# Who reads the slot table, and when: moving slot reads to SyncE and spreading small work over attention tiles

### Which function is being tuned?

```python
for t in range(S):                       # attention: B=4, H=8, S=768, D=64
    state = gamma * state + einsum(k[t], v[t])
    y[t] = scale * einsum(q[t], state)
x = y as (3072, 512)
# mixture 1 (E=8 experts, 512 -> 1024 -> 512), then mixture 2 on its result
logits = x @ w_gate + modality_bias[modality_id]      # mixture 1
e = argmax(logits); gate = softmax(logits)[e]
out[rows of e] = gate * (relu(x @ w1[e]) @ w2[e])
# mixture 2: no bias, and out is also multiplied by sigmoid(x @ w_output_gate)[e]
```

### What was edited?

Slot reads of blocks 0 to 4 move from ScalarE's program into SyncE's; blocks 2 and 3 may be read before the last scatters when the first expert already has enough rows. SyncE asks for all four last attention loads ahead of the first weights. The scatters of a chunk go out one in each tile, two chunks later, and the position chain (`place`) is cut into `weigh_chunk` and `place` in two tiles; `choose_first` moves from the third tile of chunk 4 to the first of chunk 5. The first weights' splits move towards block 0, one of them behind block 0's hidden split; VectorE makes `x_lo` of block 1. GpSimd empties the slot table after the first chunk instead of before it.

```diff
-FIRST_PARTS = ((0,), (1, 2), (3,), (4, 5))
+FIRST_PARTS = ((), (), (0,), (1, 2))
+KNOWN = 4
...
 # SyncE
+            def read_slots(j):
+
+                wait(sp, meta_in, j * 16)
+                if j < 2:
+                    row = sp.value_load(t_row[0:1, j:j + 1], min_val=0, max_val=E * REGION)
+                elif j < KNOWN:
+                    known = sp.value_load(t_early[0:1, 0, j - 2:j - 1], min_val=1, max_val=2)
+                    col = sp.value_load(t_early[0:1, 1, j - 2:j - 1], min_val=2, max_val=2 * KNOWN - 1)
+                    sp.wait_ge(rows_known, known)
+                    row = sp.value_load(t_row[0:1, bass.ds(col, 1)], min_val=0, max_val=E * REGION)
+                else:
+                    sp.wait_ge(rows_known, 2)
+                    row = sp.value_load(t_row[0:1, KNOWN + j:KNOWN + j + 1], min_val=0, max_val=E * REGION)
+                sp.dma_start(meta[:, j], slots[bass.ds(row, P)]).then_inc(meta_in, 16)
+
-            last_qkv(0)
-            last_qkv(1)
+            for b in range(B):
+                last_qkv(b)
             sp.wait_ge(first_known, 1)
             chosen = sp.value_load(t_first[0:1, 0:1], min_val=0, max_val=E - 1)
-            load_first(chosen, 0)
-            load_first(chosen, 1)
-            last_qkv(2)
-            load_first(chosen, 2)
-            last_qkv(3)
-            for ch in range(3, NCH):
+            for ch in range(STAGES):
                 load_first(chosen, ch)
+            sp.wait_ge(early_slots, EARLY * 16)
+            read_slots(0)
+            read_slots(1)
+            for ch in range(STAGES, NCH):
+                load_first(chosen, ch)
+            for j in range(2, KNOWN + 1):
+                read_slots(j)
...
 # ScalarE
-                        if b == 2:
-                            act.wait_ge(early_slots, EARLY * 16)
-                            read_slots(0)
...
-                    if m == 0:
+                    if m == 0 and not known:
                         read_slots(j + 4)
                     split_h(j)
+                    if m == 0 and known:
+                        first_part(NCH - 1)
...
-                    read_slots(1)
                     split_x(0)
                     keep_x(C - 1, B - 2)
+                    first_part(3)
                     keep_xT(C - 1, B - 1)
-                    first_part(NCH - 2)
                     keep_x(C - 1, B - 1)
+                    first_part(4)
                     chunk_exp(C - 1)
-                    first_part(NCH - 1)
+                    first_part(5)
+                    first_part(6)
                     relu(0)
                     split_x(1)
-                    act.wait_ge(late_slots, (NT - EARLY) * 16)
-                    read_slots(2)
-                    read_slots(3)
                     step(0)
...
 # GpSimd
             for c in range(C - 1):
                 for b in range(B):
                     decay_q(c, b)
+                    if c > 1:
+                        place_x(c - 2, [b])
+                if c == 0:
+                    empty_slots()
                 if c == 1:
                     pool.wait_ge(empty_out, 32)
-                if c > 0:
-                    place_x(c - 1, range(B))
             decay_q(C - 1, 0)
+            place_x(C - 3, range(B))
...
-                    place_x(C - 1, range(2))
-                    rest_x(1)
-                    place_x(C - 1, range(2, B))
-                    rest_h(0)
+                    place_x(C - 1, range(B))
                     for s in x_out:
                         pool.wait_ge(s, NT // 2 * 16)
+                    rest_h(0)
                     gather(2)
...
 # VectorE
                     if c > 0 and b == 2:
+                        weigh_chunk(c - 1)
+                    if c > 0 and b == 3:
                         place(c - 1)
-                        if c - 1 == PICK:
-                            choose_first()
+                    if c == PICK + 2 and b == 0:
+                        choose_first()
...
             add_bias(C - 1, B - 2)
-            rest_first(NCH - 2)
+            rest_first(3)
             add_bias(C - 1, B - 1)
             choose(C - 1)
+            rest_first(4)
+            weigh_chunk(C - 1)
             place(C - 1)
-            rest_first(NCH - 1)
+            rest_first(5)
+            dve.wait_ge(xfull_ready[0], 2)
+            v.tensor_tensor(x_lo[:], x_full[:], x_hi[:].bitcast(F32), ALU.subtract).then_inc(xlo_ready[0], 1)
+            rest_first(6)
+            rest_first(7)
...
-                v.tensor_tensor(t_row[:, 0:NB], row, over, ALU.add).then_inc(rows_known, 1)
+                dve.wait_ge(late_slots, (NT - EARLY) * 16)
+                v.tensor_tensor(t_row[:, KNOWN:KNOWN + NB], row, over, ALU.add).then_inc(rows_known, 1)
```

More of the change, by code:

```diff
@@ L128, in program @@
         f_cand = sb("f_cand", [P, E], F32)
-        f_one = sb("f_one", [P, 1], F32)
+        f_one = sb("f_one", [P, 3], F32)
+        f_late = sb("f_late", [1, 2], F32)
         f_first = sb("f_first", [P, E], F32)
@@ L142, in program @@
         meta = sb("meta", [P, NB + PAD + 1, ENTRY], I32)
-        t_row = sb("t_row", [1, NB + PAD + 1], I32)
-        t_row0 = sb("t_row0", [1, 2], I32)
+        t_row = sb("t_row", [1, KNOWN + NB + PAD + 1], I32)
+        t_early = sb("t_early", [1, 2, 2], I32)
         t_first = sb("t_first", [1, 1], I32)
@@ L668, in read_slots @@
             def read_slots(j):
[L669 to L672, removed]
+                act.wait_ge(meta_in, j * 16)
+                row = act.value_load(t_row[0:1, bass.ds(j + KNOWN, 1)], min_val=0, max_val=E * REGION)
                 act.dma_start(meta[:, at(j)].rearrange("p a n -> p (a n)"), slots[bass.ds(row, P)]).then_inc(meta_in, 16)
@@ L820, in _ @@
             nc.gpsimd.memset(state, 0.0).then_inc(state_zero, 1)
-            nc.gpsimd.memset(t_row[:, NB:], E * REGION)
+            nc.gpsimd.memset(t_row[:, KNOWN + NB:], E * REGION)
             nc.gpsimd.memset(lg[:], 0.0)
@@ L824, in _ @@
             nc.gpsimd.memset(meta[:], 0)
-            nc.gpsimd.memset(no_slots[:, :, 1:3], 0)
-            nc.gpsimd.memset(no_slots[:, :, 0], AWAY)
-            nc.gpsimd.memset(no_slots[:, :, 3], AWAY).then_inc(slots_empty, 1)
             nc.gpsimd.memset(xg[:], 0.0).then_inc(xg_zero, 1)
@@ L848, in place_x, with empty_slots @@
                         .then_inc(early_slots if k <= PICK else late_slots, 16)
[L850 to L853, removed]
+            def empty_slots():
+                nc.gpsimd.memset(no_slots[:, :, 1:3], 0)
+                nc.gpsimd.memset(no_slots[:, :, 0], AWAY)
+                nc.gpsimd.memset(no_slots[:, :, 3], AWAY).then_inc(slots_empty, 1)
+                pool.wait_ge(slots_empty, 1)
+                pool.dma_start(slots[0:E * REGION].rearrange("(p r) n -> p (r n)", p=P),
+                               no_slots.rearrange("p r n -> p (r n)")).then_inc(empty_out, 16)
+                pool.dma_start(slots[E * REGION:E * REGION + P], no_slots[:, 0]).then_inc(empty_out, 16)
             for c in range(C - 1):
@@ L1076, in choose, with weigh_chunk @@
                                 ALU.is_equal).then_inc(chunk_onehot, 1)
-            def place(k):
+            def weigh_chunk(k):
                 tiles = slice(k * B, k * B + B)
@@ L1088, in place @@
                      v.reciprocal(entries[:, tiles, 1].bitcast(F32), a_sum[:]))
+            def place(k):
+                tiles = slice(k * B, k * B + B)
                 link(v.tensor_tensor(a_cand[:], chunk_e(a_pos[:]), a_base[:].unsqueeze(1).broadcast_to(of_chunk),
@@ L1098, in choose_first @@
             def choose_first():
+                most, pick1, row = f_one[:, 0:1], f_one[:, 1:2], f_one[:, 2:3]
                 link(v.tensor_tensor(f_cnt[:], a_base[:], fix("region"), ALU.subtract))
-                link(v.tensor_reduce(f_one[:, 0:1], f_cnt[:], AXX, ALU.max))
-                link(v.tensor_scalar(f_cand[:], f_cnt[:], f_one[:, 0:1], None, ALU.is_equal))
+                link(v.tensor_reduce(most, f_cnt[:], AXX, ALU.max))
+                link(v.tensor_scalar(f_cand[:], f_cnt[:], most, None, ALU.is_equal))
@@ L1103, in choose_first @@
                 link(v.tensor_tensor(f_cand[:], f_cand[:], fix("rev"), ALU.mult))
-                link(v.tensor_reduce(f_one[:, 0:1], f_cand[:], AXX, ALU.max))
-                link(v.tensor_scalar(f_first[:], f_cand[:], f_one[:, 0:1], None, ALU.is_equal),
-                     v.tensor_scalar(t_first[:], f_one[0:1, 0:1], -1.0, float(E), ALU.mult, ALU.add))
-                link(v.tensor_tensor(f_cand[:], f_first[:], fix("region"), ALU.mult),
-                     v.tensor_scalar(f_other[:], f_first[:], -1.0, 1.0, ALU.mult, ALU.add))
@@ L1109, in choose_first @@
-                link(v.tensor_reduce(f_one[:], f_cand[:], AXX, ALU.add))
-                v.tensor_copy(t_row0[:, 0:1], f_one[0:1])
-                v.tensor_scalar(t_row0[:, 1:2], f_one[0:1], float(P), None, ALU.add).then_inc(first_known, 1)
```

(14 more changed lines are left out.)

### What did one profiled run look like?

How to read it: one execution, slowest core, us unless ns; L and a number is a source line. 1 busy time by engine, 2 the same in 40 slices (tenths; PEclk the granted TensorE clock), 3 DMA queues, 4 the chain that set the end, 5 groups by cost and what they waited for, 6 DMA issues and landing times. The chain is left out here.

```text
span 950.7 us, 18752 instructions
## 1 busy us (share of the span) xinstructions
PE 880.9 (93%) x5214; PEld 733.9 (77%) x5218; DVE 334.6 (35%) x539; ACT 314.5 (33%) x558; POOL 469.4 (49%) x465
## 2 busy tenths in 40 slices
PE   6999987689999999999999677999999999999993
PEld 4988886568888888888888545888888888888872
DVE  5777774730000033000003586046500385343400
ACT  1222233133433444343434202333333333333330
POOL 5244434444444455444445533555655666655542
PEclk9899987799999999999999877999999999999996
DMA  9677682450111043111103206134511454342200
GB/s 330 225 223 225 212 252 97 129 184 32 43 44 33 25 133 124 33 33 44 36 28 111 97 3 208 38 120 156 155 62 36 126 169 161 112 135 92 63 21 22
DMA packets 34459, 103.96 MB, mean 109 GB/s; under 512 B 10378, under 2 KB 10538, under 8 KB 31872
## 3 DMA queue, kind: packets, MB, share of 16 engines
q1 hardware_dynamic: 16416, 71.46, 24.2%
q0 software_dynamic: 10096, 25.71, 7.9%
q10 hardware_dynamic: 7920, 6.42, 2.0%
HBM read 87.39 MB, written 20.89 MB: 114 GB/s over the span
## 5 line engine op out<-in xcount | busy, mean ns | idle before, releaser
L558 PE MATMUL ps<-w_all,h_hi 128*128 (+1 forms) x864 | 280.0, 406 | 12.6 <-POOL h_lo L907 6.3
L1314 DVE CAST w_all<-stage 128x1024 f32 (+1 forms) x80 | 75.4, 942 | 492.3 <-PE ps L534 416.6
L534 PE MATMUL ps<-w_all,x_hi 128*128 (+1 forms) x864 | 245.0, 406 | 1.9 <-ACT x_hi L716 0.9
L558 PEld LDWEIGHTS ps<-w_all,h_hi 128*128 128x128 f32 x864 | 161.6, 192 | 48.0 <-issue 7.5
L534 PEld LDWEIGHTS ps<-w_all,x_hi 128*128 128x128 f32 x864 | 161.5, 192 | 37.3 <-issue 3.1
L558 PE MATMUL ps<-w_all,h_lo 128*128 (+1 forms) x432 | 172.4, 399 | 0.0
L907 POOL TENSOR_TENSOR h_lo<-h_full,h_hi 128x512 fp32r<-128x512 f32 x108 | 139.5, 1316 | 36.8 <-ACT h_hi L729 36.1
L900 POOL TENSOR_TENSOR x_lo<-x_full,x_hi 128x512 fp32r<-128x512 f32 x58 | 79.0, 1362 | 154.4 <-ACT x_full L717 154.4
L534 PE MATMUL ps<-w_all,x_lo 128*128 (+1 forms) x432 | 138.1, 401 | 3.9 <-POOL x_lo L900 3.9
L1316 DVE TENSOR_TENSOR w_all<-stage,w_all 128x1024 f32 (+1 forms) x80 | 118.9, 1486 | 10.6
L721 ACT ACTIVATE h_sb<-ps 128x1024 f32<-128x1024 f32 x54 | 55.4, 1026 | 172.2 <-PE ps L534 172.2
(11 more groups left out here) (210 smaller groups left out, 895.3 us busy)
## 6 DMA issues: line engine op xcount, KB each, us to landing
stage<-weights SPq DMA_DIRECT2D x88, 512.0 KB, 4.1
qkv_sb<-qkv SPq DMA_DIRECT2D x20, 1024.0 KB, 6.8
x_rows<-x_sb ACTq DMA_DIRECT2D x24, 256.0 KB, 5.1
qkv_sb<-qkv SPq DMA_DIRECT2D x4, 768.0 KB, 6.0
decay_sb<-decay SPq DMA_DIRECT2D x1, 774.0 KB, 8.6
xg<-y_rows,gather_idx POOLq DMA_INDIRECT x31, 3.5
meta<-slots ACTq DMA_DIRECT2D x30, 2.0 KB, 1.7
xg<-x_rows,gather_idx POOLq DMA_INDIRECT x29, 3.4
```

The costliest lines, as they stand in the source:

```text
L534: mm = pe.matmul(ps[:, H_BANK + n], x[:, k * P:(k + 1) * P], w[:, cols_at(off, k * FF + n * 512)], start=(k == 0 and first), stop=(k == KD ...
L558: mm = pe.matmul(ps[:, O_BANK], h[:, f * P:(f + 1) * P], w[:, cols_at(off, KD * FF + f * DM)], start=(f == 0 and first), stop=(f == KF - 1 ...
L1314: v.tensor_copy(w_hi[:, cols], raw).then_inc(whi_ready, 1)
```

### What were the times without the change?

| | before |
|---|---|
| median of the timed runs | 954.62 us |
| profiled execution, its own time | 952.51 us |
| its span | 950.7 us |
| granted TensorE clock, mean | 0.951 |
| TensorE (PE) busy | 880.9 us, 93% |
| GpSimd (POOL) busy | 469.4 us, 49% |
| VectorE (DVE) busy | 334.6 us, 35% |
| ScalarE (ACT) busy | 314.5 us, 33% |

### What happened to the run time?

Run time went down by 2.8%.

| | before | after |
|---|---|---|
| median of the timed runs | 953.15 us (948.77 to 955.08) | 926.19 us (923.88 to 927.95) |
| span of the profiled execution | 950.7 us | 922.1 us |
| granted TensorE clock, mean | 0.951 | 0.966 |
| TensorE (PE) busy | 880.9 us | 868.9 us |

The ratio of after to before is 0.9722, with a 95% interval of 0.9679 to 0.9765. The medians, of four runs each (the 954.62 us above are of three of them), differ by 27.0 us, the two profiled spans by 28.6 us. The direction was forecast; the size was not: 937 us with a range from 928 to 948.

What follows compares the result with a forecast made beforehand. TensorE was taken to bound the kernel, fully busy once expert blocks roll. Gains in the transition, less 2 to 3 us given back, plus about 2 us in the attention made some 17.5 us: 937 us, range 928 to 948.

Steps and rivals of the forecast that it cites:

- The transition: Last attention tiles to block 1, 145.3 to 194.1 us: some 15.5 us gained, the 2 to 3 given back included.
- given back: Later first-expert choice, slot reads queued behind four weight chunks, VectorE's tables behind two more splits: 2 to 3 us lost.
- TensorE's wait for ScalarE's split of block 0's hidden rows: Before block 1: with slot reads off ScalarE the split follows at once, and TensorE loses its 5.8 us wait.
- The small waits: Behind the split's wait: TensorE's waits for x_lo of block 1 and the gather of block 2, about 2.5 us gained.
- The low clock: Behind the transition's waits: 15 us of work at clock 0.6 to 0.7 would run near full, gaining about 5 us.
- The wait for block 0's rows: TensorE's wait for block 0's gather: about 5 us gained if SyncE's slot read lands some 5 us earlier.
- the attention's term: In the attention: evenly spread scatters and the shorter position chain should give about 2 us.
- The feared way to no gain: First weights and block 0's slots land after the attention; tables come no earlier; time stays at 953 to 958 us.

### Why was the prediction wrong in size?

**Main cause of the outcome.** The kernel became 27.0 us faster (953.15 to 926.19 us, ratio 0.9722; the profiled spans differ by 28.6 us) for two main reasons. In the transition from attention to expert blocks ScalarE no longer stands still for 12.73 us ahead of block 0's hidden split, the last 5.0 of them issuing three slot reads; TensorE waits less and keeps its clock there, and the stretch from the end of the last attention tile but one to block 1's turn of its hidden rows shrank from 48.7 to 34.2 us, 14.6 us. In the attention the scatters of a chunk no longer come in a row of four, and the chunk period fell from 23.7 to 20.1 us three times, so that the last attention tile but one ends 10.85 us earlier. The remaining 3.2 us lie behind block 1. The durations are measured; that the scatters' spread rather than the cut position chain gave the second part is read from the order of events in the traces and not shown by an undo.

**The transition came out near its forecast.** The forecast said 17.5 us in all, of it some 15.5 us in this stretch (18 of gains less 2 to 3 given back); it gave 14.6. Its terms came out as follows. TensorE's wait for ScalarE's split of block 0's hidden rows, put at 5.8 us, went from 5.83 to 0.63, 5.2 us. The small waits, put at 2.5 us, were for the low part of block 1's input, x_lo (1.79, gone; VectorE makes it now and not GpSimd), and for the gather of block 2 (0.84, gone), 2.6 us. The low clock, put at 5 us, has 5.4 us left for it once the waits are taken off. Before, the granted clock was 0.60 from 150 to 160 us, behind the wait of 5.11 us, and 0.66 from 180 to 190, behind the one of 5.83, so most of these windows ran at the lower of the two levels; after, it was 1.00 from 150 to 170 us, where no wait was over 0.8 us until 166. The Trainium skill, page TensorE: Matmul & The Clock Gate, section What's actually happening, has the array at 1.2 GHz after idle time and at 2.4 GHz when busy; this trace agrees.

**The wait for block 0's rows was half right.** Block 0's slot read was to land some 5 us earlier, so that TensorE's wait for the gathered rows would vanish (5 us); the wait went from 5.11 to 2.59 us. Measured from the end of the last attention tile but one, the read was issued 4.3 us ahead before (141.1 against 145.3) and 10.5 us ahead after (124.0 against 134.5). But before it landed in 4.4 us, and after, behind four weight chunks in SyncE's queue, in 7.0 us, so it landed 3.6 us earlier by this measure and not 5. The gather behind it took longer too. GpSimd's gather of block 0, before and after, and TensorE's first use of its rows at 150.46 and 137.09:

```profile
146.81 1.11 POOL L893 DMA_INDIRECT xg<-x_rows,gather_idx  x1 [0.84 <-POOL gather_idx L889]
```

```profile
132.32 1.28 POOL L913 DMA_INDIRECT xg<-x_rows,gather_idx  x1 [0.84 <-POOL gather_idx L909]
```

From its start to that use it took 3.65 us before and 4.77 after, 1.1 us more: 3.6 less 1.1 is the 2.5 us by which the wait shrank.

**What was given back in this stretch was 1.2 us, not 2 to 3.** The forecast set 2 to 3 us against the gain, for a later choice of the first expert, slot reads behind weight chunks and VectorE's tables behind two more weight splits. The slot read's part is in the wait above. The tables tell TensorE how many blocks there are and where each finds its weights, and TensorE reads them ahead of block 1's turn; it now waits 2.63 us there. Before, it waited 1.43 us at the same place although the tables had ended 18 us earlier (174.74 against 192.62), so only the 1.2 us more can be theirs. VectorE's timeline after, at the head of the tables, and where they end:

```profile
157.59 0.17 DVE L1185 TENSOR_SCALAR r_ei<-f_cnt 128x8 int32<-128x8 f32 x1
157.79 3.13 DVE L1186 TENSOR_SCALAR r_ei<-r_ei 128x8 int32<-128x8 int32 x1
160.96 0.17 DVE L1187 CAST f_nb<-r_ei 128x8 f32<-128x8 int32 x1
...
166.46 0.13 DVE L1220 TENSOR_SCALAR t_end<-f_ce 1x1 int32<-1x1 f32 x1
```

GpSimd's timeline after, of that moment:

```profile
156.50 1.83 POOL L858 DMA_INDIRECT slots<-entries,slot_idx  x1 [0.30 <-issue]
158.34 2.55 POOL L927 TENSOR_TENSOR h_lo<-h_full,h_hi 128x512 fp32r<-128x512 f32 x2
```

The tables end at 166.59, 0.6 us behind TensorE's last matmul ahead of the wait (165.41 + 0.60). Two delays stand behind that. The first is the one that the forecast named: between the end of the last position chain and the head of the tables there are 5.9 us after (151.48 to 157.39), filled with weight splits and x_lo, and 1.2 us before (165.38 to 166.56). The second it did not foresee: a shift of 8 numbers took 3.13 us and ended at 160.92, right as GpSimd's two subtractions ended at 160.89; the same instruction took 0.17 us in the kernel before, where GpSimd was issuing a scatter and not multiplying or subtracting. (Before, a scan in the same tables was stretched instead, to 1.95 us against 0.23 after, beside a GpSimd subtraction.) With only one of the two delays the tables would by these rows have ended before 166.01, at some 163.6 without the collision and 161.9 without the added splits, so it took both to cost the 1.2 us. These are estimates; no run removes one of them.

**The step that failed is the attention's term.** The forecast gave the evenly spread scatters and the shorter position chain about 2 us in the attention, without a row for it; the attention got 10.85 us shorter. In the kernel before, the chunks 2 to 4 each had one wait of TensorE of 1.7 us for VectorE's bias add. It followed when the row of four scatters had held GpSimd up: two of its decay multiplies then ran back to back, and VectorE's state multiply beside them took 2.6 us instead of 0.7. The granted clock was 0.83 to 0.88 in a window behind each wait, and the chunk lasted 23.7 us where four tiles without it take 20.1. The wait itself is less than half of the 3.6 us; the rest is the tile behind it at the lower clock, whose matmuls from the logits to the state update took 4.5 us (57.98 to 62.49) where those of the tile ahead took 2.8 (51.14 to 53.98). Three periods give 10.7 us. The term was there to be read in the kernel before: the three waits alone are 5.0 us, more than twice the 2 us forecast, and the period of 23.7 us stands against the 20.1 us that its first, undisturbed tiles point to.

The other pieces of the 10.85 us nearly cancel. The first count comes 1.2 us earlier (44.28 to 43.07), before any scatter; the last chunk lost 1.6 us; and 0.5 us are a wait of TensorE of 0.52 us at 140.79 that is gone. With the transition 0.9 us under its 15.5 and the 3.2 us behind block 1 that nothing forecast, the attention's 8.9 us too few make up the 11.1 us between the forecast 17.5 and the 28.6 of the two spans.

**In the last chunk the change lost a little.** From the count of chunk 3 to that of chunk 4 it takes 24.46 us before (115.42 to 139.88) and 26.02 us after (103.49 to 129.51), 1.6 us more. On VectorE the choice of the first expert stands in the way of the next tile's scores, and this is what the later choice, one of the reasons for the 2 to 3 us, did cost. TensorE's timeline before and after, where it waits for them:

```profile
122.76 1.16 PE L386 MATMUL ps<-qkv_sb 64*128 64x128 f32 x16 [1.99 <-DVE at_sb L1027]
```

```profile
121.97 1.25 PE L405 MATMUL ps<-qkv_sb 64*128 64x128 f32 x16 [3.68 <-DVE at_sb L1045]
```

VectorE's chain for that choice ran from 118.60 to 120.79 before and from 115.07 to 120.18 after; two of its small instructions took 1.82 and 1.22 us while GpSimd multiplied beside them. VectorE's and GpSimd's timelines after:

```profile
116.25 1.82 DVE L1128 TENSOR_SCALAR f_first<-f_cand,f_one 128x8 f32<-128x8 f32 x1
...
118.52 1.22 DVE L1134 SCALAR_TENSOR_TENSOR t_early<-f_late,fixed_sb 1x2 int32<-1x2 f32 x1
```

```profile
115.76 0.97 POOL L858 DMA_INDIRECT slots<-entries,slot_idx  x1 [0.30 <-issue]
116.74 1.29 POOL L847 TENSOR_TENSOR qd_sb<-qkv_sb,decay_sb 128x512 f32<-128x512 f32 x1
118.45 1.27 POOL L847 TENSOR_TENSOR qd_sb<-qkv_sb,decay_sb 128x512 f32<-128x512 f32 x1 [0.42 <-PE ps L431]
```

The scatter at 115.76 is the last of a row of four: the change still sends those of chunk 3 in a row (from 111.90 on), and the multiplies come right behind it, as in the kernel before. At 0.2 us each the two instructions would have let the choice end some 2.6 us sooner; that is an estimate from these rows, and more than the 1.6 us that this chunk lost. The feared way to no gain, first weights and slots that land too late, did not come about: asked for at 121.3 us, the first chunk was split on ScalarE at 130.2.

**The rest, 3.2 us, belongs to no step.** The change moves nothing behind block 1. 0.5 us of it fall right there, between block 1 and block 2 (16.99 and 16.47 us from turn to turn). The other 2.6 us fall between the turn of the first mixture's last block and that of the second mixture's second: 73.06 us before (527.38 to 600.44) and 70.43 after (501.45 to 571.88). The largest differences there are TensorE's waits for the second block's gathered rows, 1.67 us before and none after, and for x_lo, 2.08 and 1.42. All blocks between and behind took the same time in both, within 0.1 us. Why these waits differ is open, and as the four runs before spread over 6.3 us and the four after over 4.1, this part may not be the change's at all.

### What carries over to other kernels?

An engine that is half idle can still set the pace through the one moment at which it is late: look in every period of a loop for a wait that repeats, and price it by the difference between a disturbed and an undisturbed period (here 3.6 us), not by the wait's own length (1.7 us). Price a wait that grew by its growth (here 1.2 us) and not by its length (2.63 us). Small operations that wait for a long chain of other work belong in the program of an engine that has nothing else to do then; ScalarE stood 12.73 us to issue three reads. And spread short work of one engine evenly over the tiles, so that its larger instructions don't pile up against a neighbour's.

### What did the runs show of the hardware?

- VectorE instructions were stretched to the end of a GpSimd instruction beside them. The 128x512 state multiply took 2.62 to 2.65 us instead of 0.69 in each of the three chunks in which two GpSimd multiplies ran back to back around it; a shift of 8 int32 columns took 3.13 us instead of 0.17. In the kernel after, the state multiply started first (73.10 against 73.22) and took 0.69 us, and the GpSimd multiply 1.71 us instead of the 1.26 us that its shortest took. The Trainium skill, page SBUF — State Buffer, section SBUF: two separate sides, describes the pair of ports that VectorE and GpSimd share as an exclusive lock, which VectorE's instructions with two inputs in SBUF, like this multiply, need too, and which the first to start holds for its whole instruction; the state multiplies agree with it in who waits. Which instruction starts first decided there between 0.4 us on GpSimd and 1.9 us on VectorE.
- The small instructions don't agree with that order by the profile's start times. The shift began at 157.79, 0.55 us before the first of GpSimd's subtractions (158.34), and the one of 1.82 us began at 116.25, 0.49 us before GpSimd's multiply (116.74); both times GpSimd was still issuing a scatter. Each should have ended within 0.25 us, and each lasted until GpSimd was done (160.92 against 160.89, 118.07 against 118.03). Start times on GpSimd are rough, so what held them from the start is open.
- The lock-like wait ran through two GpSimd instructions and not one: the state multiply began at 77.93, within the first, and ended at 80.55, 0.56 us behind the end of the second (79.99). It did so in all three chunks.
- The slot read of 2 KB, in SyncE's queue behind four loads of 512 KB, landed 7.0 us after its issue; reads of the same size with nothing ahead of them took 1.6 us (131.7, 152.6 and 166.7 us of the kernel after). Outside SyncE's queue it was not as short either: in the kernel before, the read that ScalarE issued at 141.1, behind one store of 256 KB of its own and while SyncE's weight chunks were loading, took 4.4 us.
